# Two feed-forward blocks behind chunked attention: the products by one level of Strassen's algorithm on pairs of token tiles

**Trace summary.** The page is one execution under the profiler, slowest core; times in us unless marked ns, Lnnn a source line. Parts: engine busy times, 40 slices in busy tenths (PEclk is TensorE's granted clock), DMA queues, the critical chain, the costliest instruction groups (busy, mean ns, idle before and its releaser), DMA issues.

```text
span 1862.0 us, 25333 instructions
## 1 busy us (share of the span) xinstructions
PE 1827.6 (98%) x9864; PEld 1468.3 (79%) x9864; DVE 809.6 (43%) x1246; ACT 395.2 (21%) x644; POOL 130.1 (7%) x66
## 2 busy tenths in 40 slices
PE   7899999999999999999999999999999999999999
PEld 5678778878788777878788888878888788878887
DVE  5865646465656556564652222222222222222222
ACT  1222222222222222222221111111121112111111
POOL 5900000000000000001550000000000000000000
PEclk8999999999999999999999999999999999999999
DMA  8322222221213132213220201010100101010000
GB/s 182 113 52 63 37 69 45 63 52 41 58 34 80 35 80 35 64 23 136 90 68 1 68 1 68 1 69 0 37 31 1 69 0 68 0 69 1 23 1 23
DMA packets 208533, 90.86 MB, mean 49 GB/s; under 512 B 192032, under 2 KB 198176, under 8 KB 206368
## 3 DMA queue, kind: packets, MB, share of 16 engines
q1 hardware_dynamic: 204960, 63.99, 14.0%
q10 hardware_dynamic: 1152, 16.78, 2.1%
q0 software_dynamic: 2304, 8.39, 1.4%
HBM read 62.91 MB, written 26.21 MB: 48 GB/s over the span
## 4 chain that ended last, share of the span: by engine, by line
PE 94%; DVE 3%; SPq 1%; issue 1%; DMA 0%; ACT 0%; DVEq 0%
PE acc L336 37%; PE hb L336 36%; PE ab L336 16%; PE ab L374 2%; PE ab L350 2%; DVE tmp L674 1%; DVE hid L677 1%; SPq L203 1%; DVE tmp L652 0%; DMA kn<-in_k 0%; SPq L221 0%; PE acc L361 0%; DVE pt L663 0%; DVE total L648 0%; DVE total L646 0%
## 5 line engine op out<-in xcount | busy, mean ns | idle before, releaser
L336 PE MATMUL hb<-x,w 128*128 128x512 f32 x3024 | 749.6, 396 | 12.9 <-DVE kt L629 6.5
L336 PEld LDWEIGHTS hb<-x,w 128*128 128x128 f32 x3024 | 568.5, 188 | 151.3 <-DVE kt L629 8.6
L336 PE MATMUL acc<-hid,w 128*128 128x512 f32 x1728 | 433.7, 400 | 4.4 <-DVE hid L677 4.4
L336 PEld LDWEIGHTS acc<-hid,w 128*128 128x128 f32 x1728 | 321.9, 189 | 80.4 <-DVE hid L677 3.6
L336 PE MATMUL ab<-x,w 128*128 128x512 f32 x1296 | 319.6, 395 | 0.0
L336 PE MATMUL acc<-w,hid 128*128 128x512 f32 x1296 | 316.3, 395 | 0.0
L336 PEld LDWEIGHTS ab<-x,w 128*128 128x128 f32 x1296 | 243.6, 188 | 58.4
L336 PEld LDWEIGHTS acc<-w,hid 128*128 128x128 f32 x1296 | 243.4, 188 | 58.4
L674 DVE TENSOR_TENSOR tmp<-tmp 128x512 f32<-128x512 f32 x144 | 121.8, 846 | 303.0 <-ACT tmp L555 300.7
L722 DVE TENSOR_TENSOR tmp<-hb,tmp 128x512 f32<-128x512 f32 x108 | 74.7, 691 | 386.3 <-ACT tmp L599 386.3
L555 ACT ACTIVATE tmp<-hb 128x512 f32<-128x512 f32 x144 | 86.1, 598 | 588.5 <-PE hb L336 552.1
(11 more groups left out here) (32 smaller groups left out, 442.7 us busy)
## 6 DMA issues: line engine op xcount, KB each, us to landing
mid<-x ACTq DMA_DIRECT2D x8, 2048.0 KB, 6.4
x<-mid SPq DMA_DIRECT2D x8, 2048.0 KB, 7.8
vn<-in_v SPq DMA_DIRECT2D x72, 128.0 KB
qn<-in_q SPq DMA_DIRECT2D x128, 64.0 KB
kn<-in_k SPq DMA_DIRECT2D x128, 64.0 KB
out<-y_out SPq DMA_DIRECT2D x32, 256.0 KB
w_raw<-in_moe_w_in POOLq DMA_DIRECT2D x8, 512.0 KB, 4.8
w_raw<-in_moe_w_out POOLq DMA_DIRECT2D x8, 512.0 KB, 4.5
```

The lines of the kernel that those rows point to most:

```text
L336: mm = nc.tensor.matmul(dst, stat[a], mov[b], start=first and i == 0, stop=last and i == 2)
```

**Timings so far.**

| what | value |
|---|---|
| time, median of 3 runs | 1863.77 us (1862.56 to 1864.71) |
| span of the profiled execution | 1862.0 us |
| mean granted TensorE clock | 0.993 |
| TensorE busy | 1827.6 us, 98% |
| weight loads of TensorE busy | 1468.3 us, 79% |
| VectorE busy | 809.6 us, 43% |
| ScalarE busy | 395.2 us, 21% |
| GpSimd busy | 130.1 us, 7% |
| DMA | 90.86 MB, mean 49 GB/s |

**Reference program.**

```python
def _attn_ref(q, k, v):            # q, k, v: (8, 8, 576, 64)
    chunk, scale = 64, 1.0 / np.sqrt(D)
    ...
    scores = scale * np.matmul(q_c, k_c.transpose(0, 1, 2, 4, 3))
    attn = np.exp(scores - np.max(scores, axis=-1, keepdims=True))
    attn = attn / (np.sum(attn, axis=-1, keepdims=True) + 1e-09)
    return np.matmul(attn, v_c).reshape(B, H, S, D)

def _moe_ref(x, w_in, w_out):      # d_model 512, d_ff 2048
    h = np.maximum(x @ w_in, 0.0)
    return h * h @ w_out

def _moe2_ref(x, w_gate, w_val, w_out):   # d_model 512, d_ff 1536
    g = x @ w_gate
    silu = g * (1.0 / (1.0 + np.exp(-g)))
    return (silu * (x @ w_val)) @ w_out
```

**Modification.** Tokens are taken in four pairs of tiles of 512 and one pair of 256 (the left-over tile cut in two). A product of a pair with the weights is a two by two block product, done with seven block products instead of eight (the form of Strassen's algorithm by Winograd, numbers 1 to 7 below), each still of three matmuls. A pair goes through a feed-forward block in a "half" (`h`, ten of them); each takes half of the hidden features at a time (`ch`), with an in stage of turns of 14 steps and an out stage of 7 products over all quads of hidden blocks. A step is six matmuls and reads one piece of weights of 256 KB from a ring of 16, streamed from DRAM. The seven combinations of each lot of weights are made once, in half lots (`m`, 68 of them, ten before the products begin): GpSimd combines, ScalarE rounds, VectorE (GpSimd for the first ten) takes the remainder, and a DMA stores them in `wd`. The hidden values and the input `x` are combined and split for each of the seven products as well, by GpSimd, ScalarE and VectorE; the splits of hidden values go through a ring of four (`sr`). The sums behind the products are formed from PSUM banks, of which some are copied by ScalarE and added by VectorE. Eight units of attention come before the products; the other 28 lie in the in stages of the first six halves. The output of the second block is transposed back on TensorE. The diff, cut to its core:

```diff
+    HALVES = [(0, 0), (1, 0), (0, 1), (2, 0), (1, 1), (3, 0), (2, 1), (4, 0), (3, 1), (4, 1)]
+    NH = len(HALVES)
+    FFN = [f for _, f in HALVES]
+    WIDTH = [COLS // 2 if p == LEFT else COLS for p, _ in HALVES]
+    QUADS = (w_in.shape[1] // (2 * P), w_gate.shape[1] // (2 * P))
+    NK = (QUADS[0] // 2, QUADS[1] // 2)
+    TURNS = (NK[0] // 2, NK[1])
+    IN_ORDER = ((0, 1), (0, 5), (1, 1), (1, 5), (0, 6), (0, 2), (1, 6), (1, 2),
+                (0, 7), (0, 3), (1, 7), (1, 3), (0, 4), (1, 4))
+    OUT_ORDER = (1, 2, 6, 5, 7, 4, 3)
+    X_ORDER = (4, 1, 5, 2, 6, 7, 3)
+    SLOT = {1: 1, 2: 3, 3: 2, 4: 7, 5: 4, 6: 6, 7: 5}
+    RING, SRING = 16, 4
...
+    MAKE = {}
+    n_made = EARLY
+    for key, count in (((0, 0, 0), 5), ((0, 0, 1), 5), ((0, 0, "out"), 8), ((0, 1, 0), 5), ((0, 1, 1), 5),
+                       ((1, 0, 0), 5), ((1, 0, 1), 5), ((1, 0, "out"), 6), ((1, 1, 0), 4), ((1, 1, 1), 4),
+                       ((2, 0, 0), 4), ((2, 0, 1), 2)):
+        MAKE[key] = range(n_made, n_made + count)
+        n_made += count
...
+    ATTEND = {}
+    n_unit = N_FIRST
+    for key, count in ([((0, ch, j), 2) for ch in range(2) for j in range(2)] +
+                       [((h, ch, j), 1) for h in range(1, 6) for ch in range(2) for j in range(2)]):
+        ATTEND[key] = list(range(n_unit, n_unit + count))
+        n_unit += count
...
+    wd = nc.dram_tensor("wd", (N_LOTS, 7, P, 2, 2 * P), F32, kind="Internal").ap()
+    xd = nc.dram_tensor("xd", (NH, P, 2, 2, 2, COLS), F32, kind="Internal").ap()
...
         @block.sync
...
+            def load_piece(t, lot, i, first):
+                if t >= RING:
+                    sp.wait_ge(step, t - RING + 1)
+                if first:
+                    for m in lotted(lot):
+                        sp.wait_ge(w_stored[stage_of(m)], 16 * times_of(m))
+                sp.dma_start(f32(ring[:, t % RING].rearrange("p c a n -> p (c a n)")),
+                             wd[lot, SLOT[i] - 1].rearrange("p c n -> p (c n)")).then_inc(w_loaded[t % RING], 16)
+                for n in qk_at.get(t, []):
+                    load_qk(n)
+                for n in v_at.get(t, []):
+                    load_v(n)
...
         @block.gpsimd
...
+            def combine(m):
+                at = stage_of(m)
+                raw = f32(made[at][:, :, 1, :])
+                pool.wait_ge(raw_loaded[at], 32 * times_of(m))
+                nc.gpsimd.tensor_tensor(raw[:, 4:6], raw[:, 0:1].to_broadcast([P, 2, P]), raw[:, 1:3],
+                                        ALU.subtract).then_inc(w_sum, 1)
+                pool.wait_ge(w_sum, 3 * m + 1)
+                nc.gpsimd.tensor_tensor(raw[:, 6], raw[:, 2], raw[:, 4], ALU.subtract).then_inc(w_sum, 1)
+                pool.wait_ge(w_sum, 3 * m + 2)
+                nc.gpsimd.tensor_tensor(raw[:, 7], raw[:, 3], raw[:, 6], ALU.subtract).then_inc(w_sum, 1)
+            def cut_early(m):
+                w = made[stage_of(m)]
+                pool.wait_ge(w_hi, m + 1)
+                nc.gpsimd.tensor_tensor(w[:, 1:8, 1, :], f32(w[:, 1:8, 1, :]), f32(w[:, 1:8, 0, :]),
+                                        ALU.subtract).then_inc(w_lo_early, 1)
...
+            def sum_quad(h, ch, j, kk):
+                n, q_no = WIDTH[h], QUAD[h, ch] + kk
+                if FFN[h] == 0:
+                    pool.wait_ge(hidden, 8 * (TURN1[h, ch] + j) + 8)
+                else:
+                    pool.wait_ge(glu, 8 * (TURN2[h, ch] + j) + 8)
+                if ENTRY[h, ch]:
+                    pool.wait_ge(s_lo, ENTRY[h, ch])
+                nc.gpsimd.tensor_tensor(hsum[:, kk, :n], hid[:, kk, 2, :n], hid[:, kk, 3, :n], ALU.add).then_inc(h_sum, 1)
+                pool.wait_ge(h_sum, 2 * q_no + 1)
+                nc.gpsimd.tensor_tensor(hid[:, kk, 2, :n], hid[:, kk, 2, :n], hid[:, kk, 0, :n],
+                                        ALU.subtract).then_inc(h_sum, 1)
+            def more(h, which, t, d):
+                n, o = WIDTH[h], 2 * h + 1
+                pool.wait_ge(o_evac, 8 * o + which + 2)
+                pair = ev[:, {O_X1: 0, O_U2: 2, O_P5: 4, O_U3: 0}[which]:][:, 0:2, :n]
+                nc.gpsimd.tensor_tensor(pair, pair, cr[:, t, d, :, :n], ALU.add).then_inc(o_more, 1)
...
+            def x_s1(h):
+                x_quarter(h, 1, 0)
+                pool.wait_ge(x_lo, 7 * h + 1)
+                nc.gpsimd.tensor_tensor(x_raw(h, 5), xr[:, 1, 0, :, :WIDTH[h]], xr[:, 1, 1, :, :WIDTH[h]],
+                                        ALU.add).then_inc(x_sum, 1)
...
         @block.tensor
...
+            def product(dst, stat, mov, first, fresh):
                 for i, (a, b) in enumerate(((0, 0), (0, 1), (1, 0))):
+                    mm = nc.tensor.matmul(dst, stat[a], mov[b], start=first and fresh and i == 0, stop=i == 2,
+                                          skip_group_check=True)
                 return mm
...
+            def in_stage(h, ch):
+                f, n = FFN[h], WIDTH[h]
+                for j in range(TURNS[f]):
+                    units = ATTEND.get((h, ch, j), [])
+                    for s, (g, i) in enumerate(IN_ORDER):
+                        t = in_done(h, ch, j, s) - 1
+                        x_bank, y_bank, z_bank = role(USE[h, ch, "in"] + j, g)
+                        dst = {1: x_bank, 6: x_bank, 7: x_bank, 4: x_bank, 2: y_bank, 5: z_bank, 3: z_bank}[i]
+                        landed(t)
+                        in_waits(h, ch, j, g, i)
+                        for c in range(2):
+                            mm = product(dst[:, :n], [ring[:, t % RING, c, a, :] for a in range(2)],
+                                         [xo[:, i - 1, a, c, :n] for a in range(2)], c == 0, i in (1, 2, 5))
+                        mm.then_inc(step, 1)
+                        if s == 2:
+                            for unit in left_open(h, ch, j):
+                                weigh(unit)
+                        if s == 3 and units:
+                            score(units[0])
...
+                        if s == 10 and units:
...
+                            weigh(units[0])
+                        if s == 11 and units[1:]:
+                            score(units[1])
...
+            def out_stage(h, ch):
+                f, n = FFN[h], WIDTH[h]
+                for ii, i in enumerate(OUT_ORDER):
+                    for kk in range(NK[f]):
+                        e = ENTRY[h, ch] + ii * NK[f] + kk
+                        t = out_done(h, ch, ii, kk) - 1
+                        landed(t)
+                        pe.wait_ge(s_lo, e + 1)
+                        for d in range(2):
+                            x_bank, y_bank, z_bank = role(USE[h, ch, "out"], d)
+                            dst = {1: x_bank, 6: x_bank, 7: x_bank, 2: y_bank, 4: y_bank, 5: z_bank, 3: z_bank}[i]
+                            if kk == 0:
+                                out_waits(h, ch, i, d)
+                            mm = product(dst[:, :n], [ring[:, t % RING, d, a, :] for a in range(2)],
+                                         [sr[:, e % SRING, a, :n] for a in range(2)], kk == 0, i in (1, 2, 5, 4))
+                        mm.then_inc(step, 1)
+                        if ii == 0 and kk == 2:
+                            for unit in left_open(h, ch, "out"):
+                                weigh(unit)
...
         @block.scalar
...
+            def cut_w(m):
+                w = made[stage_of(m)]
+                act.wait_ge(w_sum, 3 * m + 3)
+                nc.scalar.activation(w[:, 1:8, 0, :], f32(w[:, 1:8, 1, :]), ACT.Copy).then_inc(w_hi, 1)
+            def store_w(m):
+                w = made[stage_of(m)]
+                if m < EARLY:
+                    act.wait_ge(w_lo_early, m + 1)
+                else:
+                    act.wait_ge(w_lo, m - EARLY + 1)
+                act.dma_start(wd[m // 2, :, :, m % 2, :].rearrange("i p n -> p i n"),
+                              f32(w[:, 1:8].rearrange("p i a n -> p i (a n)"))).then_inc(w_stored[stage_of(m)], 16)
...
+            def cut_h(h, ch, e):
+                f, n = FFN[h], WIDTH[h]
+                ii, kk = divmod(e, NK[f])
+                i, no = OUT_ORDER[ii], ENTRY[h, ch] + e
...
+                if no >= SRING:
+                    act.wait_ge(step, entry_step(no - SRING))
+                nc.scalar.activation(sr[:, no % SRING, 0, :n], raw_of(h, i, kk), ACT.Copy).then_inc(s_hi, 1)
...
         @block.vector
...
+            def cut_w(m):
+                w = made[stage_of(m)]
+                dve.wait_ge(w_hi, m + 1)
+                nc.vector.tensor_tensor(w[:, 1:8, 1, :], f32(w[:, 1:8, 1, :]), f32(w[:, 1:8, 0, :]), ALU.subtract).then_inc(w_lo, 1)
+            def total_in(h, ch, j, g, which):
+                f, n, turn = FFN[h], WIDTH[h], TURN[h, ch] + j
+                x_bank, y_bank, z_bank = role(USE[h, ch, "in"] + j, g)
+                b, s, src, copy, at = {"11": (0, (5, 7), y_bank, 0, X1), "22": (3, (8, 10), x_bank, 4, P5),
```

(278 more changed lines are left out.)

1143 lines of the change are left out of this document (676 added, 467 removed).

**Predicted.** TensorE was taken to bound the kernel before. Products (1341 and 220 us), attention 70, turning back 12 and start 72 gave 1715 us; waits of 90 and 80 us made it 1885 us, between 1785 and 2000 us.

**Effect.** Slower: a run takes 29.3% more time than it did.

The changed kernel takes 2409.35 us (median of 4 runs, 2401.43 to 2410.62) and the kernel before 1863.63 us beside it. The ratio is 1.2926 with a 95% interval of 1.2895 to 1.2956, so the kernel is 29% slower: 546 us more.

A forecast was written before the change was run, and what follows sets the result against it.

The forecast's parts named there:

- the making of the weights: First two halves: weights combined, cut, stored and read back beside attention make TensorE wait, 80 us.
- the later attention: The 28 attention units behind the start: 2.5 us each, taken from TensorE's time, 70 us in all.
- The wait in the output stages: Eight output stages with GpSimd working beside VectorE: TensorE waits 10 to 12 us in each, about 90 us.
- The start: Until the products run freely: about 72 us, from about 46, with eight attention units and ten half lots of weights.
- The saving in products: Feed-forward products: an eighth removed; four pairs of tiles take 5712 matmuls of 512 columns, 1341 us.
- The left-over pair: Pair of 256 columns in the feed-forward products: 1428 matmuls, estimated at 155 ns each, 220 us.

**Why the prediction was wrong.**

The forecast was 1885 us, between 1785 and 2000 us, slower more likely than faster. The way was right and the size was not; the kernel took 2409.35 us, 524 us more. By the runs, 273 us of that are the making of the weights, 213 us the later attention, and 38 us all the rest together.

- **The weights made beside the products are the main cause, and I mis-sized them.** I put 80 us on the first two halves (a half is one pair of token tiles through one feed-forward block) for weights that are combined, cut, stored and read back beside attention. With the making of the 58 late half lots left out, the kernel took 2056.74 us, 353 us less. I had priced the making as engine work and never followed its chain. With only two buffers, a half lot is loaded only when an earlier one's store has landed. Store (5.9 us), load (3.5 us with its issue), combination (1.8 us) and rounding follow each other, 11.2 us in the round read from the trace, and five rounds are due in a turn whose matmuls take 20 us. ScalarE and VectorE run their instructions in program order, so each wait of the chain also held the sums and splits that TensorE needed: VectorE waited 157.8 us for the chain in the 420 us of the first half, and TensorE was idle for 187 us of them.
- **What part is waiting.** With the making's engine work kept and its loads and stores taken out the kernel took 2190.37 us. With transfers of the same size put back that nobody waits for it took 2209.00 us. So about 200 us are waits for transfers to land, 19 us traffic and issue, and 134 us the engine work with the waits between engines that it brings. The transfers put back go from DRAM to DRAM, so a cost of the real ones' landing in on-chip memory, if there is one, is within the 200 us; how the 134 us divide further was not measured. The Trainium skill, "DMA: Bandwidth & Descriptors", section "Anatomy of one DMA — SWDGE (gpsimd) path", says that a transfer issued from GpSimd has a fixed cost of about 2 us, most of it the confirmation that the data has landed. The trace agrees in kind: a load of two times 128 KB, issued by GpSimd, took 2.07 us more after its issue.
- **Attention was priced by TensorE alone.** I gave its 28 later units 2.5 us each, 70 us. With late making already out, leaving them out took the time from 2056.74 to 1773.25 us, 283 us or 10.1 us a unit. VectorE does a whole unit ahead of the first sum of a turn. I had about 8 us for that in the text and did not put them on the path; with the waits inside the unit, 12.4 to 15.6 us passed between its first instruction and that sum. TensorE's waits for the copy behind that sum fell from 68.4 to 2.3 us without the units, and those for transposed q and k from 91.4 to 42.8 us. Behind the first 75 us TensorE was idle for 145 us less and busy for 138 us less: the units' own matmuls, and the lower clock of what followed a wait. The run leaves out all of a unit, on every engine, so that its place on VectorE is the reason is read from the traces and was not tested by moving it. The difference between 283 and 70 us, 213 us, is the second large miss.
- **The wait in the output stages held.** I expected GpSimd beside VectorE to slow the splits of hidden values and to cost TensorE 10 to 12 us in each of eight output stages, 90 us. With neither late making nor later attention, TensorE waited for these splits 48 times, 87.2 us in all. The place was right too: in the second half there 10.7 of 12.4 us lie in the later of its two output stages. That the sum comes so near is in part luck, as the waits are uneven: 11.0 to 12.5 us in the later full halves of the first block and 3.9 to 11.4 us in those of the second. In 25 of the 48 waits, 52.8 us, the split that ended the wait had taken 1.5 to 2.9 us, where one of 512 columns that overlapped nothing of GpSimd took 0.69 us. The Trainium skill, "SBUF — State Buffer", section "Who interferes with whom", says that a VectorE instruction with two inputs in on-chip memory contends with a GpSimd instruction that reads it. The trace of the changed kernel agrees: between 1385 and 2010 us 46 of 140 such splits overlapped GpSimd and took 1613 ns on average, the 94 others 686 ns. No run takes GpSimd's work out of these stages.
- **The start was too short:** the first feed-forward matmuls ran at 98 us, not 72. TensorE stood 21 us for one pair of transposed inputs, as VectorE waited 23.1 us there for a load of k to land.
- **What else held.** The saving in products is real: in a full half of the second block with no making and no attention TensorE was busy for 177.64 us, 235 ns for each of the 756 large matmuls, within a stretch of 185 us. The left-over pair at 256 columns took 212 us against my 220. Without late making and later attention the kernel took 1773.25 us, which is 87 us less than the 1860.29 us of the kernel before, though that one includes all its attention.
- **The clock went down with the waits.** In the first half of the changed kernel the granted clock was 0.74; in the kernel before it was 0.993 on average. Six large matmuls took 2.90 us at 0.50 behind a wait and 1.63 us at 1.00 in a fed stretch. No run separates the clock's part from the waits that lowered it, and it is contained in the 353 and 283 us.

**What to carry to other kernels.**

Price an added chore by its chain, not by its busy time: with few buffers a load, its work and the landing of its store make one round, and the round has to be shorter than the work it is laid beside. An engine that runs its instructions in program order hands a wait of a side chain on to everything behind it. So a late piece of side work may do better behind what frees TensorE's banks, or on an engine that carries nothing for TensorE; neither was tried here. Work that was priced at 2.5 us of TensorE's time took 10.1 us of the kernel's when it stood on VectorE ahead of a sum that TensorE's banks waited for.

**What the runs showed of the hardware that was not expected.**

The streamed weights cost little: 1190 transfers of 256 KB, and TensorE has no wait for one of them in its list of waits. All traffic together was 193 GB/s on average and 312 GB/s in the first half of 256 columns, with a DMA share of 0.90 there, and TensorE still busy for 88.94 of 105 us.

Matmuls of 256 columns, each with a weight load of 128x128, cost little more than half of those of 512. In that half (2010 to 2115 us), by line and form (count, busy us, mean ns):

```profile
L537 PE MATMUL bank<-sr,ring 128*128 128x256 f32 x336 | 48.0, 303 | 15.5 <-DVE sr L1219 12.9 <-issue 2.5
L537 PE MATMUL bank<-xo,ring 128*128 128x256 f32 x301 | 38.7, 285 | 0.6 <-ACT ev L837 0.5
```

38.7 us for 301 is 129 ns each, 55% of the 235 ns of 512 columns; 48.0 us for 336, in the output stages with their waits, is 143 ns. VectorE from 1385 to 2010 us, where GpSimd worked now and then:

```profile
L1219 DVE TENSOR_TENSOR sr<-hid,sr 128x512 fp32r<-128x512 f32 x120 | 115.0, 984 | 67.9 <-ACT sr L907 67.7
L1238 DVE TENSOR_TENSOR cr<-bank,ev 128x512 f32<-128x512 f32 x48 | 30.4, 680 | 6.7 <-PE bank L537 6.7
```

The form with both inputs in on-chip memory (L1219) averaged 984 ns, where a subtraction of this size and form took 693 ns in the kernel before with GpSimd idle. The sum with one input from PSUM (L1238) averaged 680 ns: the 13 that overlapped a GpSimd instruction took 678 ns, the 35 others 681 ns.
